# The last 768 tokens of layer 1's first projection: 32 tiles of eight quadrant products, or 28 tiles of seven and four plain ones

### What does this kernel compute?

```python
# q, k, v: (4, 8, 576, 64); x after attention: 2304 tokens x 512
scores = q @ k.T / sqrt(64)            # causal mask, softmax over the keys
local  = softmax(scores) @ v
phi    = where(q > 0, q, exp(q) - 1) + 1
mem    = (phi @ M_prev) / (phi @ z_prev + 1e-6)
x      = g * mem + (1 - g) * local     # g = sigmoid(beta), by head

h = x @ moe_w_in                       # layer 1, first projection: 512 -> 2048
g = where(h >= 1, h, where(h <= -1, 0, (h + 1)**2 / 4))
x = g @ moe_w_out                      # layer 1, second projection: 2048 -> 512

h = x @ moe2_w_in                      # layer 2, first projection
x = (maximum(h, 0) + alpha * minimum(h, 0)) @ moe2_w_out
```

### Which lines change?

The 768 tokens become two blocks of 384. Features are taken in pairs of tiles (u and u + 8), the contraction of 512 in two halves; with the two token blocks that makes 2 x 2 quadrants. The pair u = 0 is computed plainly (four tiles of twelve matmuls); for each of the pairs 1 to 7 four output tiles come from seven products of six matmuls, with 384 columns each. Four mixes T of x quadrants are formed by GpSimd and VectorE at the end of the attention stage and split by ScalarE and VectorE; four sums of weight quadrants are formed per unit by GpSimd and split likewise. ScalarE and VectorE join the products. The last ten weight chunks of the second projection are rounded by ScalarE during that projection. The product quadrants are those of the unit scheme that layer 2 uses. The diff, cut to its core:

```diff
+PW = (T - RING) // 2
+BEFORE = 6
...
+            def t1_of(eng, c, done, n):
+                t = t_raw[:, 0, c, :]
+                eng.tensor_tensor(t, part_of_x(0, 0, 1, c), part_of_x(0, 0, 0, c), ALU.subtract).then_inc(done, 1)
+                eng.wait_ge(done, n + 1)
+                eng.tensor_tensor(t, t, part_of_x(1, 0, 1, c), ALU.add).then_inc(done, 1)
+                eng.wait_ge(done, n + 2)
+                eng.tensor_tensor(t, t, part_of_x(1, 0, 0, c), ALU.subtract).then_inc(done, 1)
+                eng.wait_ge(done, n + 3)
...
+                pool.wait_ge(s_xhi, 2 * PAIRS - 4)
+                pool.wait_ge(s_xlo, 2 * PAIRS - 4)
+                t1_of(pool, 0, s_tmix, 0)
+                t1_of(pool, 1, s_tmix, 3)
+                pool.wait_ge(s_xhi, 2 * PAIRS - 2)
+                pool.wait_ge(s_xlo, 2 * PAIRS - 2)
+                t3_of(pool, 0, s_tmix, 6)
+                t2_of(pool, 0, s_tmix, 9)
+                t4_of(pool, 0, s_tmix, 11)
...
+                dve.wait_ge(s_tmix, 6)
+                dve.wait_ge(s_xlo, 2 * PAIRS)
+                t2_of(dve, 1, s_tmix2, 0)
+                t4_of(dve, 1, s_tmix2, 2)
+                t3_of(dve, 1, s_tmix2, 4)
...
+            def split_b_hi(eng, n):
+                eng.wait_ge(s_bstage[n % 2], 16 * (n // 2 + 1))
+                if n < BEFORE:
+                    eng.tensor_copy(wb_hi[:, n, :], w_stage[:, n % 2, :]).then_inc(s_bhi, 1)
+                else:
+                    eng.wait_ge(s_pprod[3], HALF_F - 1)
+                    eng.wait_ge(s_pc12, HALF_F - 1)
+                    eng.activation(wb_hi[:, n, :], w_stage[:, n % 2, :], ACT.Copy).then_inc(s_bhi, 1)
...
+            def p_add(pool, u):
+                n = 4 * (u - 1)
+                pool.wait_ge(s_praw[u % 2], 32 * ((u + 1) // 2))
+                pool.tensor_tensor(p_quad(u, 4), p_quad(u, 0), p_quad(u, 1), ALU.add).then_inc(s_psum, 1)
+                pool.tensor_tensor(p_quad(u, 6), p_quad(u, 2), p_quad(u, 0), ALU.subtract).then_inc(s_psum, 1)
+                pool.wait_ge(s_psum, n + 2)
+                pool.tensor_tensor(p_quad(u, 5), p_quad(u, 4), p_quad(u, 2), ALU.subtract).then_inc(s_psum, 1)
+                pool.wait_ge(s_psum, n + 3)
+                pool.tensor_tensor(p_quad(u, 7), p_quad(u, 3), p_quad(u, 5), ALU.subtract).then_inc(s_psum, 1)
+            def p_hi(act, u):
+                act.wait_ge(s_psum, 4 * u)
+                after(act, s_pprod[3], u - 2)
+                act.activation(p_sums(0, u), p_raw(u)[:, 4 * QUAD:8 * QUAD], ACT.Copy).then_inc(s_pshi, 1)
...
+            def p_lo(dve, u):
+                dve.wait_ge(s_pshi, u)
+                dve.tensor_tensor(p_sums(1, u), p_raw(u)[:, 4 * QUAD:8 * QUAD], p_sums(0, u).bitcast(F32),
+                                  ALU.subtract).then_inc(s_pslo, 1)
...
+            T_ORDER = [(0, 0), (0, 1), (1, 0), (2, 0), (3, 0), (1, 1), (3, 1), (2, 1)]
...
+            def t_hi(act, n):
+                j, c = T_ORDER[n]
+                if n == 0:
+                    act.wait_ge(s_h, FED)
+                    act.wait_ge(s_tmix, 13)
+                if c and j:
+                    act.wait_ge(s_tmix2, (0, 2, 7, 4)[j])
+                act.activation(t_part(0, j, c), t_raw[:, j, c, :], ACT.Copy).then_inc(s_thi, 1)
...
+            def t_lo(dve, n):
+                j, c = T_ORDER[n]
+                dve.wait_ge(s_thi, n + 1)
+                dve.tensor_tensor(t_part(1, j, c), t_raw[:, j, c, :], t_part(0, j, c).bitcast(F32), ALU.subtract)\
+                   .then_inc(s_tlo, 1)
...
+            def p_bank(u, i):
+                return psum[:, (4 if u % 2 else 1) + i, 0:PW]
...
+            def p_copy_r1(act, u):
+                act.wait_ge(s_pprod[1], u)
+                after(act, s_pc11, u - 2)
+                act.activation(p_r1(u), p_bank(u, 0), ACT.Copy).then_inc(s_pr1, 1)
...
+            def p_make_v(dve, u):
+                dve.wait_ge(s_pprod[6], u)
+                dve.wait_ge(s_pr1, u)
+                after(dve, s_pu3, u - 1)
+                after(dve, s_pu4, u - 1)
+                dve.tensor_tensor(p_v(), p_bank(u, 1), p_r1(u), ALU.add).then_inc(s_pv, 1)
...
+            def p_make_c21(dve, u):
+                dve.wait_ge(s_pprod[4], u)
+                p_free(dve, u, 2)
+                dve.tensor_tensor(p_stage(2), p_bank(u, 1), p_u3(u), ALU.add).then_inc(s_pc21, 1)
...
+                def plain(q):
+                    f, at = HALF_F * (q // 2), PW * (q % 2)
+                    if q == 0:
+                        pe.wait_ge(s_scaled, NT * PAIRS)
+                        pe.wait_ge(s_turn_sb, len(USES))
+                        pe.wait_ge(s_xhi, 2 * PAIRS)
+                        pe.wait_ge(s_xlo, 2 * PAIRS)
+                    for c in range(KC):
+                        for i in range(3):
+                            mm = pe.matmul(psum[:, q, 0:PW], (wa_hi, wa_hi, wa_lo)[i][:, f, c * P:c * P + P],
+                                           (x_hi, x_lo, x_hi)[i][:, c, at:at + PW],
+                                           start=c == 0 and i == 0, stop=c == KC - 1 and i == 2)
+                    mm.then_inc(s_plain, 1)
...
+                def p_product(u, n, bank, a, b):
+                    for c in range(2):
+                        for i in range(3):
+                            mm = pe.matmul(p_bank(u, bank), p_weights(u, a, (0, 0, 1)[i], c),
+                                           p_operand(b, (0, 1, 0)[i], c),
+                                           start=c == 0 and i == 0, stop=c == 1 and i == 2)
+                    mm.then_inc(s_pprod[n], 1)
...
+                def pp1(u):
+                    if u == 2:
+                        pe.wait_ge(s_plain_out, 4)
+                    after(pe, s_pc11, u - 2)
+                    p_product(u, 1, 0, (0, 0), (0, 0))
+                def pp6(u):
+                    pe.wait_ge(s_pslo, u)
+                    if u == 1:
+                        pe.wait_ge(s_tlo, 8)
+                    after(pe, s_pc21, u - 2)
+                    p_product(u, 6, 1, 2, 2)
+                def pp5(u):
+                    if u == 1:
+                        pe.wait_ge(s_hcopy, FED)
+                    after(pe, s_pc12, u - 2)
+                    p_product(u, 5, 2, 1, 1)
+                def pp2(u):
+                    pe.wait_ge(s_pr1, u)
+                    p_product(u, 2, 0, (0, 1), (1, 0))
+                def pp7(u):
+                    pe.wait_ge(s_pv, u)
+                    p_product(u, 7, 1, 3, 3)
+                def pp4(u):
+                    pe.wait_ge(s_pu3, u)
+                    p_product(u, 4, 1, (1, 1), 4)
+                def pp3(u):
+                    pe.wait_ge(s_pu4, u)
+                    pe.wait_ge(s_pc22, u)
+                    p_product(u, 3, 2, 4, (1, 1))
...
-                for n in range(NH):
+                for q in range(4):
+                    plain(q)
+                for u in range(1, HALF_F):
+                    pp1(u)
+                    if u > 1:
+                        pp4(u - 1)
+                    pp6(u)
+                    if u > 1:
+                        pp3(u - 1)
+                    pp5(u)
+                    pp2(u)
+                    pp7(u)
+                project(0)
+                pp4(HALF_F - 1)
+                pp3(HALF_F - 1)
+                for n in range(1, NH):
...
+                for n in range(5):
+                    t_hi(act, n)
+                for n in range(5, 8):
+                    t_hi(act, n)
+                copy_plain(act, 0)
+                copy_plain(act, 1)
+                p_hi(act, 1)
+                p_hi(act, 2)
+                copy_plain(act, 2)
+                copy_plain(act, 3)
+                for u in range(1, HALF_F):
+                    p_copy_r1(act, u)
+                    if u == 5:
+                        square(act, 0)
+                    if u == 6:
+                        round_g(act, 0)
+                        square(act, 1)
+                    if u == 7:
+                        round_g(act, 1)
+                        square(act, 2)
+                    if 1 < u and u + 1 < HALF_F:
+                        p_hi(act, u + 1)
+                round_g(act, 2)
...
+                p_add(pool, 1)
+                p_add(pool, 2)
+                for f in range(BEFORE):
+                    split_b_hi(pool, f)
+                    split_b_lo(pool, f)
+                    if f + 3 < HALF_F:
+                        p_add(pool, f + 3)
+                for f in range(BEFORE, FT):
...
+                for n in range(8):
+                    t_lo(dve, n)
+                p_lo(dve, 1)
+                p_lo(dve, 2)
+                for u in range(1, HALF_F):
+                    if u > 1:
+                        p_make_c21(dve, u - 1)
+                    p_make_v(dve, u)
+                    if u > 1:
+                        p_make_c12(dve, u - 1)
+                    p_make_u4(dve, u)
+                    if 1 < u and u + 1 < HALF_F:
```

(203 more changed lines are left out.)

22 lines of the change are left out of this document (7 added, 15 removed).

### Where does the old version spend its time?

How to read it: one execution, slowest core, us unless ns; L and a number is a source line. 1 busy time by engine, 2 the same in 40 slices (tenths; PEclk the granted TensorE clock), 3 DMA queues, 4 the chain that set the end, 5 groups by cost and what they waited for, 6 DMA issues and landing times.

```text
span 988.9 us, 15001 instructions
## 1 busy us (share of the span) xinstructions
PE 968.8 (98%) x5328; PEld 787.2 (80%) x5328; DVE 606.4 (61%) x1165; ACT 466.0 (47%) x971; POOL 356.5 (36%) x315
## 2 busy tenths in 40 slices
PE   6889999999999999999999999999999999999998
PEld 4657777777777788988988888888888888888887
DVE  6886555565555500255777993555577786666655
ACT  5886666666566522445655663333233223232323
POOL 6886555334333047000113651866465310000000
PEclk9999999999999999999999999999999999999999
DMA  5343443333321146431433321444456554343413
GB/s 162 118 156 122 135 130 115 123 119 102 100 88 67 47 156 227 131 115 60 155 96 98 104 87 54 139 150 149 171 204 223 200 161 136 99 139 96 141 62 107
DMA packets 74473, 124.73 MB, mean 126 GB/s; under 512 B 8352, under 2 KB 21152, under 8 KB 74400
## 3 DMA queue, kind: packets, MB, share of 16 engines
q1 hardware_dynamic: 74400, 123.78, 38.5%
HBM read 81.28 MB, written 42.47 MB: 125 GB/s over the span
## 4 chain that ended last, share of the span: by engine, by line
PE 92%; POOL 5%; issue 1%; DMA 1%; DVE 1%; SPq 0%; ACT 0%; POOLq 0%
PE psum L1482 20%; PE psum L196 20%; PE psum L1485 20%; PE psum L1499 15%; PE psum L821 3%; PE psum L833 3%; PE psum L1556 2%; PE psum L882 2%; PE psum L875 2%; PE psum L865 1%; PE psum L825 1%; PE psum L811 1%; POOL wa_lo L450 1%; POOL phi_z L421 1%; DMA k_raw<-in_kT 1%
## 5 line engine op out<-in xcount | busy, mean ns | idle before, releaser
L1117 ACT ACTIVATE g_hi<-h_first 128x512 fp32r<-128x512 f32 (+1 forms) x108 | 63.8, 591 | 144.4 <-PE psum L1485 88.3
L196 PE MATMUL psum<-x_lo,wa_hi 128*128 128x512 f32 (+1 forms) x320 | 123.0, 385 | 0.0
L196 PE MATMUL psum<-x_hi,wa_lo 128*128 128x512 f32 (+1 forms) x320 | 123.0, 384 | 0.0
L196 PE MATMUL psum<-x_hi,wa_hi 128*128 128x512 f32 (+1 forms) x320 | 120.5, 377 | 0.0
L1482 PE MATMUL psum<-g_lo,wb_hi 128*128 128x512 f32 (+1 forms) x320 | 117.7, 368 | 0.0
L1482 PE MATMUL psum<-g_hi,wb_hi 128*128 128x512 f32 (+1 forms) x320 | 117.7, 368 | 0.0
L1482 PE MATMUL psum<-g_hi,wb_lo 128*128 128x512 f32 (+1 forms) x320 | 117.7, 368 | 0.0
L1122 DVE TENSOR_TENSOR g_lo<-h_first,g_hi 128x512 fp32r<-128x512 f32 (+1 forms) x108 | 70.9, 657 | 68.3 <-ACT g_hi L1117 68.0
L1485 PE MATMUL psum<-wa_hi,g_hi 128*128 128x512 f32 x288 | 112.0, 389 | 0.0
L1485 PE MATMUL psum<-wa_hi,g_lo 128*128 128x512 f32 x288 | 112.0, 389 | 0.0
L1485 PE MATMUL psum<-wa_lo,g_hi 128*128 128x512 f32 x288 | 112.0, 389 | 0.0
(11 more groups left out here) (183 smaller groups left out, 2122.1 us busy)
## 6 DMA issues: line engine op xcount, KB each, us to landing
spill<-stage SPq DMA_DIRECT2D x128, 256.0 KB, 2.1
h_first<-spill SPq DMA_DIRECT2D x88, 256.0 KB, 2.6
h_more<-spill SPq DMA_DIRECT2D x40, 256.0 KB, 2.6
q_nat<-in_q_nat SPq DMA_DIRECT2D x16, 320.0 KB, 3.4
v_nat<-in_v_nat SPq DMA_DIRECT2D x16, 320.0 KB, 3.5
q_raw<-in_qT SPq DMA_DIRECT2D x15, 320.0 KB, 3.6
k_raw<-in_kT SPq DMA_DIRECT2D x15, 288.0 KB, 3.2
w_in_stage<-in_w_in SPq DMA_DIRECT2D x16, 256.0 KB, 2.8
```

The lines of the kernel that those rows point to most:

```text
L196: mm = pe.matmul(hid1(n), w[:, f, c * P:c * P + P], x[:, c, at:at + t], start=step == 0, stop=step == STEPS - 1)
L1117: act.activation(g_hi[:, n % G_RING, 0:t], h_in(n, t), ACT.Copy).then_inc(s_ghi, 1)
```

### What were the times without the change?

| what | value |
|---|---|
| time, median of three | 990.44 us |
| time of the profiled execution | 990.66 us |
| its span | 988.9 us |
| PE (TensorE matmul) busy | 968.8 us, 98% of the span |
| DVE (VectorE) busy | 606.4 us, 61% |
| ACT (ScalarE) busy | 466.0 us, 47% |
| POOL (GpSimd) busy | 356.5 us, 36% |
| granted TensorE clock | 1.0 over the span |
| share of PE in the chain of waits | 92% |

### What happened to the run time?

Run time stayed within half a per cent, up by 0.34%.

The changed kernel took 993.93 us (median of seven, 993.49 to 994.57) beside 990.45 us before (median of seven): a ratio of 1.0034, 95% interval 1.0022 to 1.0046. It is slower by 3.5 us, where 985.4 us was forecast. The profiled execution has a span of 992.0 us against 988.9.

The account below looks back on a forecast made before the run. TensorE was taken to set the time, with no stall around the first projection's matmuls and 98% busy over the span. The sum was 990.44 - 7.3 + 0.9 + 1.1 + 0.3 = 985.4 us, range 983.5 to 988.0.

Parts of the forecast that it names:

- Gross gain of 7.3 us from fewer columns: First projection on TensorE: 342 matmuls of 384 columns at 0.174 us, 59.5 us, replace 384 matmuls taking 66.79 us.
- A start 0.9 us later, since the plain tiles need the last pair's x_lo: Start of the first projection: plain tiles wait for x_lo, ending at 351.14, where TensorE used to start at 350.30; 0.9 us lost.
- 1.1 us for the start of the products: After the plain tiles: VectorE's first low part of sums ready near 361, TensorE wants it at 360.6; with GpSimd delays, 1.1 us lost.
- 0.3 us for VectorE being nearly full in units 5 to 7 and in the next tiles: VectorE's 5.2 us plus up to 2 us activation work against TensorE's 7.3; next projection's fourth tile slightly late, 0.3 us lost.
- The other side: First projection's units: VectorE misses each product's hand-over, TensorE stalls over 1.1 us a unit, near 993 us; slower given 0.05.

### Why was the prediction wrong?

The forecast was 985.4 us; it came out at 993.9, slower than before. The main cause is that GpSimd's sums of weight quadrants, and behind them its split of a first weight chunk, run beside VectorE's subtractions at the start of the products and nearly double their time, so that TensorE stands idle for 5.33 us and then finds its clock halved. With all work kept and GpSimd's second set of sums and what follows it moved behind VectorE's first low part of sums, the kernel took 988.67 us; with the first two sets cut to 32 of 256 columns and that split moved back as well, it took 988.74. Of the 8.5 us between forecast and result, the start of the products makes 6.7 (7.8 in place of 1.1) and the next projection 1.3 (1.6 in place of 0.3), by the profiled execution; the small rest lies in the other terms and in the difference between span and time.

- **Gross gain of 7.3 us from fewer columns.** Right within 0.3 us. A matmul of 384 columns was put at 0.174 us and took 0.175; the gain was 7.0 us. (The check of the old stage from its matmuls, given as 66.7 us, comes to 66.6; the measured 66.79 was used.)
- **A start 0.9 us later, since the plain tiles need the last pair's x_lo.** Right: TensorE waited 0.91 us, and started 0.7 us later than before.
- **1.1 us for the start of the products.** This is the step that failed. It priced VectorE's 15 subtractions at 0.56 us each, put GpSimd beside them in the same stretch, and let it delay only its own results. The duration was read from a subtraction that takes one operand from PSUM, at 344.88 us, where GpSimd was idle. In the changed kernel the first five subtractions did take 0.56 us; the ten after GpSimd's first sum had begun took 0.96 us or more (the eight low parts 8.44 us in all, against 4.08 with the small sums and the later split). The first low part of sums was ready at 365.9, not 361, though TensorE wanted it at 360.4, near the forecast's 360.6. Wait and clock together cost 5.5 + 2.3 = 7.8 us. The kernel before already showed the effect, in layer 2, where a VectorE subtraction of 512 elements with both operands in SBUF took 0.68 or 1.25 us, and the GpSimd sum beside it 1.24 or 0.74, by which of them began first:

```profile
718.52 0.68 DVE L1184 TENSOR_TENSOR w_odd<-h_first,w_odd 128x512 fp32r<-128x512 f32 x1
718.57 1.24 POOL L1165 TENSOR_TENSOR raw_even<-raw_even 128x256 f32<-128x256 f32 x1
...
728.00 0.74 POOL L1162 TENSOR_TENSOR h_first<-h_first 128x256 f32<-128x256 f32 x1 [4.88 <-DMA h_first<-in_w_in]
728.04 1.25 DVE L1184 TENSOR_TENSOR w_even<-raw_even,w_even 128x512 fp32r<-128x512 f32 x1
```

- **The clock was left out.** While TensorE idled its granted clock fell from 1.00 to 0.50 (2.4 to 1.2 GHz) near 364 us, and 15 matmuls ran at 0.32 us. With 30 filler matmuls in the wait the clock stayed at 1.00; timed, that gave only 0.6 us, with overlapping ranges, where the trace gives 2.3. With no wait longer than 1.7 us (second sums later) or 1.0 us (small sums) the clock did not fall either. With the second sums later the waits fell by 3.3 us and the time by 5.3, which again leaves about 2 us for the clock, as an estimate.
- **0.3 us for VectorE being nearly full in units 5 to 7 and in the next tiles.** Too small, and by another path. The units ran with next to no wait, but the next projection lost 1.6 us by a path that was not considered: the last ten weight chunks, moved into it, closed a ring of square, rounding, GpSimd's low part and clip, 2.93 us round against 2.73 us of matmuls. With the rounding put ahead of the square, the projection's 948 matmuls took 194.46 us in place of 196.05, though the whole kernel gained only 0.8 us, as later units of the first projection waited in turn.
- **The other side.** It was seen as VectorE missing hand-overs in every unit and 993 us. The time is near that, the mechanism is not: one wait at the start, and a ring after the units.

The VectorE subtraction that reads one operand from PSUM (L1273) kept its 0.56 us beside a GpSimd sum, in the run with the second sums later. By the Trainium skill, "SBUF — State Buffer", section "Who interferes with whom", a VectorE instruction with two inputs in SBUF contends with a GpSimd instruction that reads SBUF, and one with at most one SBUF input, outside the two-port modes, does not. The traces agree in both: 0.56 to 0.97 us for the first kind, 0.56 unchanged for the second. The rule would have told which of the forecast's VectorE durations could not be carried over.

The half clock after an idle stretch fits what the Trainium skill, "TensorE: Matmul & The Clock Gate", section "What's actually happening", states: that the clock gate goes by how busy the array has been. The granted clocks with and without the filler matmuls, 1.00 and 0.50, agree.

What stays open: how the slowdown divides exactly, since the runs that remove one cause each leave waits elsewhere; why the filler matmuls gave back so little of the clock's price in timed executions; and how far the kernel would come with the later sums and the earlier rounding together, for which there is no run.

### What carries over to other kernels?

A duration read from a profile holds for the company that the instruction had there. When a change puts GpSimd to work beside VectorE instructions with two SBUF inputs, price them as if they took turns (here 0.56 became 0.97 us and more), above all at a start where a chain of such instructions leads to TensorE. An instruction with a single SBUF input is not safe for that alone: the clip went from 0.42 to 1.53 us. When moving split work into another stage, follow the ring of engines once around, with the contended durations, and compare it with the tile's matmul time; the order on one engine may break it. And a wait of TensorE has a second price behind it once it is long enough for the clock to fall: 5.3 us did it here, 1.7 us did not.

### What did the runs show of the hardware?

- GpSimd is slowed as well: its sums of 256 elements took 0.92 to 1.05 us beside VectorE's SBUF subtractions at the start of the products, and 0.73 to 0.74 us where VectorE read PSUM or waited.
- A VectorE clip (one SBUF input, 512 elements, 0.42 us alone) that begins beside a 1.29 us GpSimd subtraction took 1.53 us, as long as the two-input maximum beside the same subtraction (1.51, against 0.69 alone).
